# Key pooling a slot pair earlier, and pooled scores issued right behind the local scores, in a fused attention and MLP kernel

## The chip, the cores and the metric

One Trainium2 chip, one core. The metric is the device time of one execution in microseconds (us). TensorE (PE) multiplies, VectorE (DVE) and ScalarE (ACT) work elementwise and reduce, GpSimd (POOL) helps with elementwise work, and SyncE's queue (SPq) issues nearly all DMAs.

## What is computed

Attention over q, k, v of shape (4, 8, 576, 64), then two MLPs on 2304 tokens of width 512. Cut to what matters:

```python
q_d, k_d, v_d = means over groups of 4 tokens        # 144 pooled tokens
out_up = repeat(softmax(q_d @ k_d.T / 8) @ v_d, 4)   # pooled attention
s = where(abs(i - j) < 4, q @ k.T / 8, -1e9)         # local band
x = out_up + softmax(s) @ v                          # (2304, 512)
h = x @ w_in;  x = (h * clip(h + 3, 0, 6) / 6) @ w_out
out = max(x @ w1, x @ w2, x @ w3) @ moe2_w_out
```

## The kernel before

**Work.** The 32 heads are 16 *pairs* of heads, n = 0 to 15, of 128 partitions each. Pairs 0 to 3 go through a first stage of their own, which the change does not touch. Pairs 4 to 15 are *streamed*: their work is spread between the matmuls of the first MLP. That MLP runs in 80 *steps* (5 chunks of tokens by 16 slices of the hidden width); every fp32 product is three matmuls (lines L891, L892, L893) on high and low halves. A step s holds `hidden` (12 matmuls, `bank<-xs,w`) of a step ahead, and `add_out(s)` (12 matmuls, `bank<-gs,w`). Between them lie VectorE and ScalarE work: `gate_relu` (ACT L1337), `gate` (DVE L1712), `gate_high` (ACT L1343) and `gate_low` (DVE L1719).

**The order.** Every engine has its own queue, filled in the order of the program text and worked strictly in that order; waits are on semaphores. Each step has two *slots*, 2s and 2s + 1, and each engine's function `attend(slot)` issues what the streamed pairs have in that slot. A table written by hand gives each pair its first slot:

```python
FIRST = {4: 0, 5: 7, 6: 14, 7: 21, 8: 30, 9: 38, 10: 46, 11: 54, 12: 62, 13: 70, 14: 78, 15: 86}
STAGES = (0, 1, 2, 5, 6)
```

So pair n, first slot a, has: in slot a on DVE `turn_k` (L1574, transposes the keys from `k_blocks` to `kT_a`), `pool_q` (L1546) and `pool_k` (L1556), which sum groups of four into `qd_a` and `kd_a`; in a + 1 on PE `scores_local` (L953, 20 matmuls recorded as 40) and on DVE `mask_local` (L1588, two instructions), `max_local` (L1596), `sub_local` (L1603); in a + 2 on PE `scores_down` (L970, 4 matmuls recorded as 8) and on DVE `max_down` and the sums; in a + 3 the pooled sums; in a + 4 DVE turns the queries of the next pair (`turn_q`, L1566); in a + 5 PE transposes the probabilities (`turn_local` L983, `turn_down` L997); in a + 6 PE multiplies with the values (L1008, L1031) and DVE adds the results into `x` (`put_x`, L1670).

On PE a step is: hidden of a later step, `attend(2s)`, `add_out(s)`, `attend(2s + 1)`. On DVE: `gate(s + 1)`, `attend(2s)`, `gate_low(s + 1)`, `attend(2s + 1)`. Ten streamed pairs have an even first slot, so their local scores stand in an odd slot, behind `add_out`; pairs 5 and 7 have an odd one, and their local scores stand between `hidden` and `add_out`.

**Banks and waits around the change.** All streamed pairs use the same three PSUM banks and the same `qT_a`, `kT_a`, `qd_a`, `kd_a`. `scores_local` writes banks `ba` and `bb`; `mask_local` reads both out of PSUM into `lp_a`, one instruction a bank, each of which raises `s_madd`; `scores_down` writes the same two banks and so waits on both:

```python
pe.wait_ge(s_pool, 2 * n + 2)                  # both poolings of pair n
pe.wait_ge(s_madd, 2 * (n - PAIRS) + 2)        # both banks read by mask_local
```

`turn_k(n)` waits for the keys' four DMAs, for `scores_local` of pair n - 1 (`s_sl`) and for both poolings of pair n - 1 (`s_pool`). The keys are loaded by SyncE in its own fixed order; `load_k(n)` waits for `turn_k(n - 1)`.

Of the kernel before, what the change touches and what calls it, by code (L numbers as in the profile page):

```python
# [61 lines left out]
def attention_moe_kernel(  # L62
# [18 lines left out]
    PAIRS = H // 2  # L81
    NP = B * PAIRS
# [100 lines left out]
    STAGES = (0, 1, 2, 5, 6)  # L183

    def at_slot(slot):

        return [(n, slot - a) for n, a in FIRST.items() if 0 <= slot - a <= STAGES[4]]
# [8 lines left out]
    def splits_of(slot):  # L196
        found = [EARLY[slot]] if slot in EARLY else []
        late = [(n // PAIRS, n // PAIRS, n % PAIRS) for n, a in FIRST.items() if slot == a + STAGES[4]]
        return found, late
# [56 lines left out]
    with ExitStack() as ctx:  # L256
# [76 lines left out]
        def land(n):  # L333
            return (land_a, land_b, land_c, land_d)[n] if n < PAIRS else land_s
# [5 lines left out]
        def tiles(n):  # L340
            return work_b if n == 1 else work_c if n == 2 else work_a
# [544 lines left out]
        def _(pe):  # L886
# [42 lines left out]
            def scores_local(n):  # L929
                t = tiles(n)  # L930

                if n < PAIRS:
                    pe.wait_ge(s_cqk, 4 * n + 4)
                else:
                    pe.wait_ge(s_turn, 2 * (n - PAIRS) + 2)

                    pe.wait_ge(s_x, 2 * n)
                if n < PAIRS:

                    pe.wait_ge(s_mb, 5)  # L940
                    pe.wait_ge(s_idb, 1)
                    for x in range(2):
                        for h, dst in enumerate((t.ba, t.bb)):
                            rows = slice(h * KW, (h + 1) * KW)
                            mm(dst[x * KW:(x + 1) * KW, 0:TPH * KW], identb[rows, rows],
                               maskb[rows, x].rearrange("p t w -> p (t w)"), start=True, stop=False,
                               skip_group_check=True)
                for i in range(TPH):
                    for x in range(2):
                        for h, dst in enumerate((t.ba, t.bb)):  # L950
                            a = QW * tile_of(h, x, i)
                            rows = slice(h * D, (h + 1) * D)
                            mine = mm(dst[x * KW:(x + 1) * KW, i * KW:(i + 1) * KW], t.qT[rows, a:a + KW],  # L953
                                      t.kT[rows, a:a + KW], start=n >= PAIRS, stop=True, skip_group_check=True)
                mine.then_inc(s_sl, 1)

            def scores_down(n):
                t = tiles(n)

                pe.wait_ge(s_pool, 2 * n + 2)  # L960


                if n < PAIRS:
                    pe.wait_ge(s_lsub, n + 1)
                else:
                    pe.wait_ge(s_madd, 2 * (n - PAIRS) + 2)
                for i in range(2):
                    for h, dst in enumerate((t.ba, t.bb)):
                        rows = slice(h * D, (h + 1) * D)
                        mine = mm(dst[0:DT, i * SD:(i + 1) * SD], t.qd[rows, i * DT:(i + 1) * DT],  # L970
                                  t.kd[rows, :], start=True, stop=True)
                mine.then_inc(s_sd, 1)

            def turn_local(n):
                t = tiles(n)
                lp = t.lp[:].rearrange("p h t w -> p (h t w)")

                pe.wait_ge(s_lnorm, n + 1)

                pe.wait_ge(s_dexp, n + 1)  # L980
                for i in range(TPH):
                    dst = t.ba[:, i * P:(i + 1) * P] if i < 4 else t.l4
                    mine = nc.tensor.transpose(dst, lp[:, i * P:(i + 1) * P], ident[:])  # L983
                    if i == 3:
                        mine.then_inc(s_tl, 1)

            def turn_down(n):
                t = tiles(n)

                pe.wait_ge(s_dnorm, n + 1)  # L990
                for h, dst in enumerate((t.d0, t.d1)):
                    if h and narrow(n):

                        pe.wait_ge(s_cl, 2 * n + 1)
                    for kt in range(2):
                        for qt in range(2):
                            mine = nc.tensor.transpose(dst[:, kt * SD + qt * DT:kt * SD + (qt + 1) * DT],  # L997
                                                       t.dp[:, h, qt, kt * DT:(kt + 1) * DT], ident[0:DT, 0:DT])
                mine.then_inc(s_td, 1)

            def values_down(n):
                t, to = tiles(n), land(n)

                pe.wait_ge(s_cd, n + 1)
                pe.wait_ge(s_vd, n + 1)
                for kt in range(2):
                    for h in range(2):
                        mine = mm(t.pd[h * D:(h + 1) * D], t.vd[:, kt, h * D:(h + 1) * D],  # L1008
                                  to.dT[:, h, kt, :], start=(kt == 0), stop=(kt == 1), skip_group_check=True)
                mine.then_inc(s_pvd, 1)  # L1010
# [25 lines left out]
            def attend(slot):  # L1036
                for n, i in at_slot(slot):
                    if i == STAGES[1]:
                        scores_local(n)
                    if i == STAGES[2]:  # L1040
                        scores_down(n)
                    if i == STAGES[3]:
                        turn_local(n)
                        turn_down(n)
                    if i == STAGES[4]:
                        values_down(n)
                        values_local(n)
# [488 lines left out]
        def _(dve):  # L1536
# [12 lines left out]
            def pool_k(n):  # L1549
                t = tiles(n)  # L1550

                if n < PAIRS:
                    dve.wait_ge(s_cqk, 4 * n + 4)
                else:
                    dve.wait_ge(s_turn, 2 * (n - PAIRS) + 2)
                vec.tensor_reduce(t.kd[:], t.kT[:, HALO:HALO + S].rearrange("p (n f) -> p n f", f=FACTOR),  # L1556
                                  AX, ALU.add).then_inc(s_pool, 1)

            def turn_q(n):

                to, t = land(n), tiles(n)

                dve.wait_ge(to.s_q, 32 + 64 * (n - PAIRS + 1))
                dve.wait_ge(s_sl, n)
                dve.wait_ge(s_pool, 2 * n)
                vec.transpose(t.qT[:, 0:S], q_blocks[:].rearrange("p n d -> p (n d)")).then_inc(s_turn, 1)  # L1566

            def turn_k(n):
                to, t = land(n), tiles(n)

                dve.wait_ge(to.s_k, 32 + 64 * (n - PAIRS + 1))
                dve.wait_ge(s_sl, n)
                dve.wait_ge(s_pool, 2 * n)
                vec.transpose(t.kT[:, HALO:HALO + S], k_blocks[:].rearrange("p n d -> p (n d)")).then_inc(s_turn, 1)  # L1574
# [100 lines left out]
            def split_low(c, b, p):  # L1675
                lo, hi, at = part(c, b)

                dve.wait_ge(s_xh, SPLIT_NO[(c, b, p)])
                vec.tensor_tensor(xs1[c % 2][:, 1, p, at:at + hi - lo], x[:, p, lo:hi],
                                  xs1[c % 2][:, 0, p, at:at + hi - lo].bitcast(F32), ALU.subtract).then_inc(s_xl, 1)  # L1680

            def attend(slot):
                early, late = splits_of(slot)
                for one in early:
                    split_low(*one)
                for n, i in at_slot(slot):
                    if i == STAGES[0]:
                        turn_k(n)
                        pool_q(n)
                        pool_k(n)  # L1690
                    if i == 4 and n + 1 < NP:
                        turn_q(n + 1)
                    if i == STAGES[1]:
                        mask_local(n)
                        max_local(n)
                        sub_local(n)
                    if i == STAGES[2]:
                        max_down(n)
                        scale_max(n)
                        inverse_local(n)  # L1700
                    if i == STAGES[2] + 1:
                        inverse_down(n)
                    if i == STAGES[4]:
                        put_x(n)
                for one in late:
                    split_low(*one)
# [303 lines left out]
```

## Time and profile before

| | us |
|---|---|
| median of 3 runs (769.42 to 769.51) | 769.44 |
| the profiled execution, its own time | 769.99 |
| span of its profile | 768.2 |
| TensorE busy | 753.4 |
| VectorE busy | 436.2 |

The profile is of one execution. Its span is 1.8 us shorter than that execution's own time, which is 0.55 us above the median. TensorE's busy time counts the stretch in which at least one matmul is in flight, and ends of matmuls are modelled; for what TensorE could do more, the starts of its instructions and its idle stretches say more than the busy share.

### The profile page before, as it was taken

What the parts mean: (1) busy time and instruction counts of PE and PEld (TensorE: products, weight loads), DVE (VectorE), ACT (ScalarE), POOL (GpSimd) and SP (SyncE); (2) the same over time, 40 slices, a digit from 0 to 9 for tenths busy, and PEclk for the clock granted to TensorE, in tenths of its full rate; (3) what the DMA queues carried; (4) which work ended last, traced back from release to release, by engine and by line L of the source; (5) the groups of instructions that cost most, each with busy time, mean ns of one, the idle gap of its engine ahead of it and who ended that gap; (6) DMA issues with size and microseconds to landing.
All of it is one profiled execution on the core that took longest, in us unless ns stands there. A gap on an engine that the chain in (4) does not pass through costs nothing.

```text
span 768.2 us, 13345 instructions
## 1 busy us (share of the span) xinstructions
PE 753.4 (98%) x5238; PEld 667.9 (87%) x5238; DVE 436.2 (57%) x828; ACT 287.1 (37%) x627; POOL 212.2 (28%) x269
## 2 busy tenths in 40 slices
PE   7899999999999999999999999999999999999998
PEld 5667878878787778878999999999989999899996
DVE  6778566466546654663446746266671655535650
ACT  5745555343333334333435435223241222412211
POOL 4957765322022112201157640022200111011110
PEclk9999999999999999999999999999999999999999
DMA  9986533222321430201437885787014750137202
GB/s 191 193 235 152 105 59 64 49 80 55 65 39 26 119 64 21 46 19 55 178 129 281 323 317 188 283 318 280 6 41 141 271 192 1 56 127 282 98 4 80
DMA packets 123851, 100.48 MB, mean 131 GB/s; under 512 B 89996, under 2 KB 108428, under 8 KB 123788
## 3 DMA queue, kind: packets, MB, share of 16 engines
q1 hardware_dynamic: 120236, 98.75, 42.4%
q10 hardware_dynamic: 3552, 0.89, 0.7%
q8 instruction: 41, 0.67, 0.4%
q14 instruction: 22, 0.18, 0.1%
HBM read 73.66 MB, written 25.95 MB: 130 GB/s over the span
## 4 chain that ended last, share of the span: by engine, by line
PE 87%; DVE 4%; POOL 4%; ACT 2%; DMA 2%; issue 1%; ACTq 0%; SPq 0%; POOLq 0%; DVEq 0%
PE bank L891 28%; PE bank L892 27%; PE bank L893 27%; DMA t_scratch<-pl 2%; PE bank L1031 1%; PE bank L1008 1%; PE bank L953 1%; PE bank L997 1%; PE bank L983 1%; PE bank L970 1%; POOL pl L854 1%; POOL dp_a L790 1%; POOL w L798 1%; ACTq L1401 0%; DVE rg L1712 0%
## 5 line engine op out<-in xcount | busy, mean ns | idle before, releaser
L893 PE MATMUL bank<-xo,wt 128*128 128x384 f32 x378 | 126.3, 334 | 0.0
L891 PE MATMUL bank<-xo,wt 128*128 128x384 f32 x378 | 126.3, 334 | 0.0
L892 PE MATMUL bank<-xo,wt 128*128 128x384 f32 x378 | 126.3, 334 | 0.0
L891 PE MATMUL bank<-xs,w 128*128 128x512 f32 (+1 forms) x320 | 120.7, 377 | 1.6 <-POOL w L798 0.7
L891 PE MATMUL bank<-gs,w 128*128 128x512 f32 (+1 forms) x320 | 120.3, 376 | 0.9 <-DVE y L1726 0.5
L1712 DVE SCALAR_TENSOR_TENSOR rg<-rg,bank 128x512 f32<-128x512 f32 (+1 forms) x80 | 50.6, 633 | 122.4 <-ACT rg L1337 122.0
L893 PE MATMUL bank<-xs,w 128*128 128x512 f32 (+1 forms) x320 | 117.8, 368 | 0.0
L892 PE MATMUL bank<-gs,w 128*128 128x512 f32 (+1 forms) x320 | 117.7, 368 | 0.0
L892 PE MATMUL bank<-xs,w 128*128 128x512 f32 (+1 forms) x320 | 117.7, 368 | 0.0
L893 PE MATMUL bank<-gs,w 128*128 128x512 f32 (+1 forms) x320 | 117.6, 368 | 0.0
L1337 ACT ACTIVATE rg<-bank,half 128x512 f32<-128x512 f32 (+1 forms) x80 | 51.6, 644 | 150.1 <-PE bank L893 150.0
L1719 DVE TENSOR_TENSOR gs<-rg,gs 128x512 fp32r<-128x512 f32 (+1 forms) x80 | 62.3, 779 | 33.0 <-ACT gs L1343 32.8
L891 PEld LDWEIGHTS bank<-xo,wt 128*128 128x128 f32 x378 | 70.9, 188 | 0.1
L892 PEld LDWEIGHTS bank<-xo,wt 128*128 128x128 f32 x378 | 70.9, 188 | 0.1
L893 PEld LDWEIGHTS bank<-xo,wt 128*128 128x128 f32 x378 | 70.9, 188 | 0.0
L891 PEld LDWEIGHTS bank<-xs,w 128*128 128x128 f32 x320 | 60.1, 188 | 11.3 <-issue 1.7
L891 PEld LDWEIGHTS bank<-gs,w 128*128 128x128 f32 x320 | 60.0, 188 | 11.1 <-issue 2.3
L893 PEld LDWEIGHTS bank<-xs,w 128*128 128x128 f32 x320 | 60.1, 188 | 7.8
L893 PEld LDWEIGHTS bank<-gs,w 128*128 128x128 f32 x320 | 60.1, 188 | 7.8
L892 PEld LDWEIGHTS bank<-xs,w 128*128 128x128 f32 x320 | 60.1, 188 | 6.7
L892 PEld LDWEIGHTS bank<-gs,w 128*128 128x128 f32 x320 | 60.1, 188 | 6.6
L1343 ACT ACTIVATE gs<-rg 128x512 fp32r<-128x512 f32 (+1 forms) x80 | 47.0, 588 | 46.3 <-DVE rg L1712 46.3
(252 smaller groups left out, 1124.4 us busy)
## 6 DMA issues: line engine op xcount, KB each, us to landing
wt<-t_scratch SPq DMA_DIRECT2D x19, 1792.0 KB, 7.7
t_scratch<-ph SPq DMA_DIRECT2D x9, 896.0 KB, 3.6
t_scratch<-pl SPq DMA_DIRECT2D x9, 896.0 KB, 5.9
b_raw<-in_moe_w_dram SPq DMA_DIRECT2D x9, 512.0 KB, 4.0
xr<-x_scratch SPq DMA_DIRECT2D x3, 1536.0 KB, 11.0
out_dram<-o_sb SPq DMA_DIRECT2D x18, 256.0 KB, 2.0
w_raw<-in_moe_w_in_dram SPq DMA_DIRECT2D x16, 256.0 KB, 4.0
w_raw<-in_moe_w_out_dram SPq DMA_DIRECT2D x16, 256.0 KB, 5.6
```

The source lines that it names most:

```text
L790: mine = g.tensor_tensor(dp[:, a:b], dp[:, a:b], t.dinv[:, a:b].unsqueeze(2).to_broadcast([DT, b - a, SD]), ALU.mult)
L798: mine = g.tensor_tensor(w1[:, f, 1, 2 * i:2 * i + 2], w1_raw[f][:, 2 * i:2 * i + 2], w1[:, f, 0, 2 * i:2 * i + 2].bitcast(F32), ALU.subtract)
L854: g.tensor_tensor(low[:, o], pl_sum[b % 2][:, o], high[:, o].bitcast(F32), ALU.subtract).then_inc(s_tl2, 1)
L891: mm(dst, w[0], m[0], start=start, stop=False, skip_group_check=True)
L892: mm(dst, w[0], m[1], start=False, stop=False, skip_group_check=True)
L893: return mm(dst, w[1], m[0], start=False, stop=stop, skip_group_check=True)
L953: mine = mm(dst[x * KW:(x + 1) * KW, i * KW:(i + 1) * KW], t.qT[rows, a:a + KW], t.kT[rows, a:a + KW], start=n >= PAIRS, stop=True, skip_g ...
L970: mine = mm(dst[0:DT, i * SD:(i + 1) * SD], t.qd[rows, i * DT:(i + 1) * DT], t.kd[rows, :], start=True, stop=True)
L1337: fn(gated(s), hidden_bank(s)[:, 0:n], ACT.Relu, bias=half[:, 0:1], scale=1.0 / 6.0).then_inc(s_relu, 1)
L1343: fn(gs[:, s % 2, 0, 0:n], gated(s), ACT.Copy).then_inc(s_gh, 1)
L1712: vec.scalar_tensor_tensor(out=gated(s), in0=gated(s), scalar=1.0, in1=hidden_bank(s)[:, 0:n], op0=ALU.min, op1=ALU.mult).then_inc(s_g, 1)
L1719: vec.tensor_tensor(gs[:, s % 2, 1, 0:n], gated(s), gs[:, s % 2, 0, 0:n].bitcast(F32), ALU.subtract).then_inc(s_gl, 1)
```

## The change

Two edits, both in which slot something is issued. On PE, `scores_down(n)` moves from slot a + 2 to slot a + 1, directly behind `scores_local(n)`. On DVE, `turn_k` and `pool_k` of pair n + 1 move from that pair's own first slot to slot a + 5 of pair n; pair 4, which has no streamed pair ahead, keeps them in its first slot. `pool_q` stays. No instruction, tile, bank or wait is added or taken away.

```diff
--- before.py
+++ after.py
@@ -1037,7 +1037,6 @@
                 for n, i in at_slot(slot):
                     if i == STAGES[1]:
                         scores_local(n)
-                    if i == STAGES[2]:
                         scores_down(n)
                     if i == STAGES[3]:
                         turn_local(n)
@@ -1685,11 +1684,15 @@
                     split_low(*one)
                 for n, i in at_slot(slot):
                     if i == STAGES[0]:
-                        turn_k(n)
+                        if n == PAIRS:
+                            turn_k(n)
+                            pool_k(n)
                         pool_q(n)
-                        pool_k(n)
                     if i == 4 and n + 1 < NP:
                         turn_q(n + 1)
+                    if i == 5 and n + 1 < NP:
+                        turn_k(n + 1)
+                        pool_k(n + 1)
                     if i == STAGES[1]:
                         mask_local(n)
                         max_local(n)
```

What it makes of the queues, first TensorE at pair 10 (slots 47 and 48). Before, the local scores are followed by `hidden` (three of its twelve rows stand here):

```order
L893 MATMUL bank<-gs,w_49 128x512
L953 MATMUL bank<-kT_a,qT_a 64x64 [waits s_x,s_turn]
L953 MATMUL bank<-kT_a,qT_a 64x64 x19
L891 MATMUL bank<-xs_1_67,w_49 128x512 [waits s_g]
L892 MATMUL bank<-xs_1_67,w_49 128x512
L893 MATMUL bank<-xs_1_67,w_49 128x512
```

and the pooled scores (L970) come after the twelfth of these, ahead of `add_out`:

```order
L893 MATMUL bank<-xs_1_67,w_49 128x512
L970 MATMUL bank<-kd_a,qd_a 72x144 [waits s_madd,s_pool]
L970 MATMUL bank<-kd_a,qd_a 72x144 x3
L891 MATMUL bank<-gs,w_49 128x512 [waits s_gl]
L892 MATMUL bank<-gs,w_49 128x512
```

Now they come between the local scores and `hidden`:

```order
L893 MATMUL bank<-gs,w_49 128x512
L953 MATMUL bank<-kT_a,qT_a 64x64 [waits s_x,s_turn]
L953 MATMUL bank<-kT_a,qT_a 64x64 x19
L970 MATMUL bank<-kd_a,qd_a 72x144 [waits s_madd,s_pool]
L970 MATMUL bank<-kd_a,qd_a 72x144 x3
L891 MATMUL bank<-xs_1_67,w_49 128x512 [waits s_g]
L892 MATMUL bank<-xs_1_67,w_49 128x512
L893 MATMUL bank<-xs_1_67,w_49 128x512
```

The group L970, with its waits on `s_madd` and `s_pool`, has moved up past twelve matmuls, which are now queued behind it. At pairs 5 and 7 the twelve are those of `add_out`.

VectorE from slot 5 of pair 9 to slot 0 of pair 10 (`qT_a`, `kT_a` are the turned queries and keys, `qd_a`, `kd_a` the pooled ones, `rg` and `gs` the gate's tiles). Before:

```order
L1719 TENSOR_TENSOR gs<-rg_72,gs 128x512
L1712 SCALAR_TENSOR_TENSOR rg_73<-rg_73,bank 128x512
L1670 TENSOR_TENSOR x<-bank,qd_a 128x232
L1670 TENSOR_TENSOR x<-bank,qd_a 128x228
L1670 TENSOR_TENSOR x<-bank,qd_a 64x116 x2
L1679 TENSOR_TENSOR xs_0_69<-x,xs_0_69 128x384
L1719 TENSOR_TENSOR gs<-rg_73,gs 128x512
L1712 SCALAR_TENSOR_TENSOR rg_72<-rg_72,bank 128x512
L1574 STREAM_TRANSPOSE kT_a<-k_blocks 128x576
L1546 TENSOR_REDUCE qd_a<-qT_a 128x144
L1556 TENSOR_REDUCE kd_a<-kT_a 128x144
L1719 TENSOR_TENSOR gs<-rg_72,gs 128x512
```

and now, where the line numbers are those of the changed file (L1573 is `turn_k`, L1555 `pool_k`, L1545 `pool_q`, L1715 `gate`, L1722 `gate_low`):

```order
L1722 TENSOR_TENSOR gs<-rg_72,gs 128x512
L1573 STREAM_TRANSPOSE kT_a<-k_blocks 128x576
L1555 TENSOR_REDUCE kd_a<-kT_a 128x144
L1715 SCALAR_TENSOR_TENSOR rg_73<-rg_73,bank 128x512
L1669 TENSOR_TENSOR x<-bank,qd_a 128x232
L1669 TENSOR_TENSOR x<-bank,qd_a 128x228
L1669 TENSOR_TENSOR x<-bank,qd_a 64x116 x2
L1678 TENSOR_TENSOR xs_0_69<-x,xs_0_69 128x384
L1722 TENSOR_TENSOR gs<-rg_73,gs 128x512
L1715 SCALAR_TENSOR_TENSOR rg_72<-rg_72,bank 128x512
L1545 TENSOR_REDUCE qd_a<-qT_a 128x144
L1722 TENSOR_TENSOR gs<-rg_72,gs 128x512
```

`turn_k` and `pool_k` of pair 10 have moved from behind the second gate to in front of the first; between that gate and the `gate_low` ahead of pair 10's mask only `pool_q` is left. The queues of SyncE, ScalarE and GpSimd keep their order.

## Rows read from the trace of the kernel before

**Rows 1.** Page, part 1: busy time, share of the span and instructions of each engine
```profile
span 768.2 us, 13345 instructions
...
PE 753.4 (98%) x5238; PEld 667.9 (87%) x5238; DVE 436.2 (57%) x828; ACT 287.1 (37%) x627; POOL 212.2 (28%) x269
```

**Rows 2.** Windows: busy us (x instructions) of PE, PEld, DVE, ACT, POOL; PEclk, DMA, GB/s
```profile
8.00:10.00 2.00, 1.21 (x48) 1.14 (x49) 1.63 (x3) 0.74 (x3) 0.00 (x0) 1.00 1.35 218
65.00:345.00 280.00, 279.52 (x2197) 223.50 (x2197) 167.06 (x324) 113.76 (x269) 83.95 (x109) 1.00 0.29 61
```

**Rows 3.** TensorE, pair 10, timeline: start us, length us, line, operation, out<-in
```profile
204.64 0.81 PE L953 MATMUL bank<-kT_a,qT_a 64*64 64x64 f32 x40
205.38 0.50 PE L891 MATMUL bank<-xs,w 128*128 128x512 f32 x1
...
208.01 0.39 PE L893 MATMUL bank<-xs,w 128*128 128x512 f32 x1
208.33 0.71 PE L970 MATMUL bank<-kd_a,qd_a 64*72 64x144 f32 x8
208.97 0.50 PE L891 MATMUL bank<-gs,w 128*128 128x512 f32 x1
```

**Rows 4.** VectorE, pair 10, timeline, the same columns
```profile
203.36 0.77 DVE L1574 STREAM_TRANSPOSE kT_a<-k_blocks 128x576 f32<-128x576 f32 x1
204.05 0.71 DVE L1546 TENSOR_REDUCE qd_a<-qT_a 128x144 f32<-128x576 f32 x1
204.68 0.74 DVE L1556 TENSOR_REDUCE kd_a<-kT_a 128x144 f32<-128x576 f32 x1
205.34 0.69 DVE L1719 TENSOR_TENSOR gs<-rg,gs 128x512 fp32r<-128x512 f32 x1
205.94 0.89 DVE L1588 TENSOR_TENSOR lp_a<-bank,mask 128x320 f32<-128x320 f32 x2
```

**Rows 5.** ScalarE, pair 10, timeline
```profile
203.48 0.63 ACT L1343 ACTIVATE gs<-rg 128x512 fp32r<-128x512 f32 x1 [0.76 <-DVE rg L1712]
```

**Rows 6.** Timeline, all engines, end of pair 11: TensorE releases VectorE
```profile
248.29 0.92 PE L1031 MATMUL bank<-lT_a,v_band_a 64*64 64x58 f32 x40
...
249.34 0.70 DVE L1670 TENSOR_TENSOR x<-bank,qd_a 128x232 f32<-128x232 f32 x2 [0.18 <-PE bank L1031]
```

**Rows 7.** Timeline, all engines, first stage: VectorE releases TensorE's L970
```profile
16.01 0.48 DVE L1622 TENSOR_TENSOR lp_b<-bank,lnm_b 128x320 f32<-128x320 f32 x1
...
16.64 0.71 PE L970 MATMUL bank<-kd_b,qd_b 64*72 64x144 f32 x8 [0.65 <-DVE lp_b L1622]
```

**Rows 8.** Timeline, all engines, pair 5, local scores and their mask
```profile
75.58 0.50 PE L891 MATMUL bank<-gs,w 128*128 128x512 f32 x1
75.67 0.69 DVE L1712 SCALAR_TENSOR_TENSOR rg<-rg,bank 128x512 f32<-128x512 f32 x1 [1.24 <-ACT rg L1337]
...
76.28 0.88 DVE L1588 TENSOR_TENSOR lp_a<-bank,mask 128x320 f32<-128x320 f32 x2
```

**Rows 9.** Timeline, all engines, pair 4: its mask, and the two waits after it
```profile
52.58 0.50 PE L891 MATMUL bank<-gs,w 128*128 128x512 f32 x1
...
53.09 0.88 DVE L1588 TENSOR_TENSOR lp_a<-bank,mask 128x320 f32<-128x320 f32 x2
...
63.36 0.69 PE L997 MATMUL bank<-ident,dp_a 72*72 72x72 f32 x8 [0.71 <-POOL dp_a L790]
...
64.74 0.50 PE L891 MATMUL bank<-xs,w 128*128 128x512 f32 x1 [0.68 <-POOL w L798]
```

**Rows 10.** TensorE's waits: line waited for: us in total, times, longest
```profile
PE bank L891 <- DVE y L1726: 0.5, 2, 0.2
```

**Rows 11.** Keys of pair 9, tile k_blocks, window 157:162: issues, and time to landing
```profile
L550 SPq DMA_DIRECT2D k_blocks<-in_k_dram x4: 497/598/2157, 157.2 to 160.7; - x4
...
DMA to landing us min/median/max: 2.9/3.8/4.8
```

**Rows 12.** VectorE, timeline, step 17
```profile
169.16 0.69 DVE L1712 SCALAR_TENSOR_TENSOR rg<-rg,bank 128x512 f32<-128x512 f32 x1 [4.41 <-ACT rg L1337]
```

## The prediction

> **What bounds the kernel now.** I read the page's busy times first, then windows, then the waits of TensorE, then timelines around single pairs. TensorE is busy 753.4 of 768.2 us [rows 1]. An average over stages could hide slack where the change acts, so the windows matter more: from 65 to 345 us, which holds eleven of the twelve streamed pairs, TensorE is busy 279.52 of 280.00 us at full granted clock [rows 2]. So 0.48 us is all that it idles there, and any wait put into its queue lengthens the kernel by its own length. VectorE is busy 167 of the same 280 us: it has room, but what counts is when, within a step, it does its work.
>
> Pair 10 shows the pattern. The local scores run from 204.64 to 205.45, the next matmul starts at 205.38, and matmuls of `hidden` follow each other at (208.01 - 205.38) / 11 = 0.24 us. The pooled scores start at 208.33 and the matmul behind them at 208.97 [rows 3]. They wait for nothing, because VectorE read the banks out (L1588, 205.94 to 206.83 [rows 4]) while TensorE did `hidden`. That cover is what the first edit takes away.
>
> **Edit 1: pooled scores behind the local scores.** They write the two banks that the local scores have just filled, and must wait until both instructions of `mask_local` have read them. So TensorE stands still from the end of the local scores until VectorE has noticed it, done both instructions, and told TensorE. The terms, for pair 10:
> - TensorE to VectorE: in rows where VectorE stood idle, 249.34 - (248.29 + 0.92) = 0.13 us [rows 6].
> - both mask instructions: 0.89 us [rows 4].
> - VectorE to TensorE, into this same group L970: 16.64 - (16.01 + 0.48) = 0.15 us [rows 7].
> - pooled scores until the next matmul starts: 208.97 - 208.33 = 0.64 us [rows 3].
>
> `hidden` then starts at 205.45 + 0.13 + 0.89 + 0.15 + 0.64 = 207.26 instead of 205.38: 1.88 us later. At its old place the group is gone: 208.97 - 208.01 = 0.96 us between neighbours becomes 0.24, which gives back 0.72. Net: **1.16 us for a pair**. Queued behind the waiting group are the twelve matmuls of `hidden` and everything after; ScalarE and VectorE wait for these, and TensorE waits for them only a step later, so the shift is passed on but not enlarged.
>
> **Edit 2: the keys' work a slot pair earlier.** The 0.13 holds only if VectorE is free when the local scores end. Before it is not: turn, two poolings and `gate_low` run without a gap from 203.36 to the mask's start at 205.94, 0.49 us after the scores' end [rows 3, 4]. With `turn_k` and `pool_k` gone from there (0.77 + 0.74), `pool_q` can end near 204.1, `gate_low` can start when ScalarE's half is there, at 203.48 + 0.63 = 204.11 [rows 5], and ends near 204.8, ahead of 205.45. So the second edit pays 0.36 of the wait that the first one makes. This holds for the nine pairs with even first slots from pair 6 on: 9 x 1.16 = **10.4 us**.
>
> At pairs 5 and 7 the local scores follow `hidden` directly. VectorE's `gate`, which needs that `hidden`, runs 75.67 to 76.36 and the mask starts at 76.28 [rows 8]; nothing moved helps there. 76.28 + 0.88 + 0.15 + 0.64 = 77.95 against 75.58, less 0.72: 1.65 us each, **3.3 us**.
>
> Pair 4 keeps its keys' work in place, so its mask ends at 53.97 as before. 53.97 + 0.15 + 0.64 - 52.58 - 0.72 = 1.46 us. But TensorE stands still twice soon after, 0.71 us for the pooled probabilities from GpSimd and 0.68 for MLP weights from GpSimd [rows 9]. Both hang on a chain VectorE, ScalarE, GpSimd that starts with this mask and not with TensorE, so it stays where it is and the 1.39 us are absorbed: **0.1 us** is left.
>
> Two waits of `add_out` on VectorE's copy of `y`, 0.5 us together, stand at pairs 8 and 12 [rows 10], where the copy follows mask, maximum and subtraction in VectorE's queue. There `add_out` now starts some 0.8 us later and the mask 0.36 us earlier, which is more than the 0.24 us that each waited: **-0.5 us**.
>
> What the moved work costs at its new place: 1.5 us on VectorE in slot 5 ahead of a gate. The tightest keys are those of pair 9, queued behind the store of `y`: last issue at 160.7, landing at most 4.8 us later, so 165.5 [rows 11]. Turn and pooling would be done at 167.0, and the next gate waits for ScalarE until 169.16 after 4.41 us of idleness [rows 12]. Nothing, then, while that idle time covers it; without the cover, up to 1.5 us a pair. The keys' DMAs keep their place on SyncE's queue and their wait for the turn ahead of them is met earlier; the four issues of a pair are the same, and GpSimd's queue is unchanged: nothing. Past 345 us all loads and sums start from the last pair's result, so they shift as a whole.
>
> **Sum:** 10.4 + 3.3 + 0.1 - 0.5 = 13.3 us on the profiled execution, 769.99 to 783.3. That execution was 0.55 us above the median of the runs, so the median should go from 769.44 to **782.7 us**.
>
> **Rivals.**
>
> *VectorE stays late.* If `gate_low`, or a `split_low` behind it, ends after the local scores in spite of the lighter queue, the mask starts as before: 206.83 + 0.15 + 0.64 - 205.38 - 0.72 = 1.52 us a pair, twelve pairs 18.2 us with nothing absorbed, 787.6. For it: in every pair the mask now follows its forerunner without idle time. Against it: the row of ScalarE leaves 0.6 us of room. This is also the upper end of the wait itself. 12 in 100.
>
> *Late keys or gates.* The moved turn waits for keys in slot 5, VectorE's queue stands, and the gate behind it comes late for TensorE. It decides from the point where keys land more than 2.1 us later than in rows 11 and 12 (167.0 against 169.16). At most 1.5 us each at some pairs on top of the forecast: about 786. 5 in 100.
>
> *The clock.* TensorE would stand still for some 1.2 us twelve times. In the window from 8 to 10 us it was busy only 1.21 of 2.00 us, and the granted clock stayed at 1.00 [rows 2], the level of 2.4 GHz. If instead each wait let it fall to 1.2 GHz for one `hidden`, its eleven intervals of 0.24 would double: 2.6 us each time, 32 us in all, 814. The Trainium skill, "TensorE: Matmul & The Clock Gate", section "A second HAM failure mode: psum-queue depth-cycling", describes such a thing: frequent micro-idles between groups of matmuls make the clock swing between its two levels. By that rule this rival would come out; the trace does not agree so far, but it has no row with as many regular pauses. 2 in 100, outside the range.
>
> *Not slower.* What would have to be so: the time in which TensorE waits is time that it lacks anyway, because VectorE or ScalarE sets the pace of a step, and the relief of VectorE pulls the steps together. Then only the savings count: the pooled scores next to the local ones could save up to 0.08 us a pair (0.72 freed, 0.64 taken), 1.0 us, and the 1.9 us of waits named above go: between 766.5 and 769.4, say 768. It decides from about 1.2 us of TensorE idle time a pair; there is 0.48 us in 280 [rows 2]. The same holds if the change did not do what it says, but the queues show that it does. 4 in 100, half of it faster, half the same.
>
> **How the numbers follow.** The forecast has 77 in 100. Its own bounds are narrow, since each term has a row: if VectorE picked up pairs 5 and 7 at once, 1.0 us less; if modelled ends and the restart after a pause are off by 0.2 us a pair, 2.4 us either way. That gives 779.5 at the low end. The high end takes in the first two rivals: 788. About 0.2% is what a measurement of this kernel can tell from no change, that is 1.5 us: faster 0.02, same 0.02, slower 0.96.
>
> **What would show it.** In the profile after: L970 behind L953 in all streamed pairs, with an idle time of about 1.2 us in front, released by `mask_local`, 12 to 15 us in the list of TensorE's waits; TensorE idle for some 14 us between 65 and 360 us; the mask starting 0.1 to 0.2 us after the local scores at nine pairs and 0.6 us at pairs 5 and 7; the waits for GpSimd after pair 4 and for `y` gone; busy times of all engines as before; the clock at 1.00 throughout. It is wrong if TensorE waits at L970 for under 0.8 us, if these waits add up and the time does not follow them, or if VectorE idles in slot 5 for keys and TensorE then waits for a gate.

## The result and the profile after

The changed kernel took 786.89 us, median of 4 runs (785.2 to 789.4), against 769.48 us for the kernel before on the same chip: a ratio of 1.021, 95% interval 1.0194 to 1.0226. On a second chip it was 786.52 us (5 runs) against 771.33 us (17 runs): 1.0205, 1.0186 to 1.0224. The forecast was 782.7 us, in a range of 779.5 to 788.0.

Part of the spread is not the change's. In some executions of both kernels the granted clock of TensorE falls to its lower level once or twice in the first stage, ahead of all changed code. The kernel before takes up to some 3 us longer in such executions, by their mean clocks. (The longest run of the changed kernel, 789.40 us at a mean clock of 0.991, has no profile; where its clock fell is not known.) Runs whose mean granted clock is 1.00 agree much better: 769.5 to 770.2 us before, 785.20 and 785.26 us after. Where two runs are compared below, *at full clock* means these. The change costs **15.7 us** at full clock (785.20 against the 769.48 above); the forecast had 13.3.

The page of the profiled execution (786.31 us); the span is 16.3 us longer. TensorE's busy time is 2.6 us longer than before [rows 1] and VectorE's 12.2 us, of which 9.2 are in `gate_low` (48 of 128x512, 1082 ns on average instead of 891):

```profile
span 784.5 us, 13345 instructions
...
PE 756.0 (96%) x5238; PEld 670.1 (85%) x5238; DVE 448.4 (57%) x828; ACT 286.6 (37%) x627; POOL 211.1 (27%) x269
```

TensorE's waits: line, what it waited for, us in total, times, longest.

```profile
PE bank L970 <- DVE lp_a L1587: 14.7, 12, 1.7
...
PE bank L891 <- DVE gs L1722: 2.0, 10, 0.2
```

The wait that the prediction named is there twelve times, with 14.7 us. The waits for `y` [rows 10] and the 0.71 us in front of L997 at pair 4 [rows 9] are gone. New, and not forecast, are the ten waits of L891 for `gate_low` (L1722 in the changed file). One of them lies at 49 us, ahead of pair 4, and stands in the profile of the second edit alone too; the other nine belong to pair 6 and pairs 8 to 15, 0.21 us each.

Windows: busy us of PE, PEld, DVE, ACT, POOL, then PEclk. Here TensorE idles 14.9 us in 294, where it idled 0.48 in 280 [rows 2], at a clock of 1.00. The first window is an instance of the lower clock in the first stage: 0.66 on average.

```profile
8.00:10.00 2.00, 1.25 (x44) 1.21 (x44) 1.41 (x2) 0.70 (x3) 0.00 (x0) 0.66 1.36 207
66.00:360.00 294.00, 279.12 (x2193) 223.24 (x2192) 177.85 (x321) 111.62 (x260) 82.31 (x108) 1.00 0.28 58
```

Pair 10 on TensorE, and VectorE around it; columns as in the timelines of before:

```profile
212.64 0.81 PE L953 MATMUL bank<-kT_a,qT_a 64*64 64x64 f32 x40
214.55 0.71 PE L970 MATMUL bank<-kd_a,qd_a 64*72 64x144 f32 x8 [1.10 <-DVE lp_a L1587]
215.20 0.50 PE L891 MATMUL bank<-xs,w 128*128 128x512 f32 x1
```

```profile
211.35 0.74 DVE L1545 TENSOR_REDUCE qd_a<-qT_a 128x144 f32<-128x576 f32 x1
212.14 0.69 DVE L1722 TENSOR_TENSOR gs<-rg,gs 128x512 fp32r<-128x512 f32 x1
213.52 0.89 DVE L1587 TENSOR_TENSOR lp_a<-bank,mask 128x320 f32<-128x320 f32 x2 [0.69 <-PE bank L953]
```

The local scores end at 213.45; the mask starts at 213.52, where VectorE has been idle for 0.69 us (before it was busy until the mask [rows 4]); the mask ends at 214.41 and the pooled scores start at 214.55. From the start of the local scores to the next large matmul it is 215.20 - 212.64 = 2.56 us, before 0.74 [rows 3]: 1.82 us more.

At the place that the pooled scores have left, between this `hidden` and `add_out`, TensorE now flows on without a stop:

```profile
217.83 0.39 PE L893 MATMUL bank<-xs,w 128*128 128x512 f32 x1
218.05 0.39 PE L891 MATMUL bank<-gs,w 128*128 128x512 f32 x1
```

The new wait comes one step later, in front of the next `add_out`. TensorE, ScalarE, GpSimd and VectorE there:

```profile
223.27 0.39 PE L893 MATMUL bank<-xs,w 128*128 128x512 f32 x1
223.86 0.50 PE L891 MATMUL bank<-gs,w 128*128 128x512 f32 x1 [0.21 <-DVE gs L1722]
224.20 0.39 PE L892 MATMUL bank<-gs,w 128*128 128x512 f32 x1
```

```profile
218.25 0.69 ACT L1336 ACTIVATE rg<-bank,half 128x512 f32<-128x512 f32 x1 [6.15 <-PE bank L893]
...
220.63 0.38 ACT L1268 ACTIVATE dp_a<-bank,dnm_a 72x144 f32<-72x144 f32 x1 [1.06 <-DVE dnm_a L1580]
...
221.97 0.20 ACT L1268 ACTIVATION_READ_ACCUMULATOR dp_a<-bank,dnm_a 72x1 f32 x1
222.06 0.63 ACT L1342 ACTIVATE gs<-rg 128x512 fp32r<-128x512 f32 x1
```

```profile
221.85 1.41 POOL L780 TENSOR_TENSOR lp_a<-lp_a,linv_a 128x320 f32<-128x320 f32 x2 [17.49 <-DVE linv_a L1645]
```

```profile
218.98 0.69 DVE L1715 SCALAR_TENSOR_TENSOR rg<-rg,bank 128x512 f32<-128x512 f32 x1 [2.85 <-ACT rg L1336]
219.58 0.81 DVE L1631 TENSOR_REDUCE dnm_a<-bank 72x2 f32<-72x288 f32 x2
...
222.73 1.08 DVE L1722 TENSOR_TENSOR gs<-rg,gs 128x512 fp32r<-128x512 f32 x1 [0.95 <-ACT gs L1342]
```

The same `gate_low` and `add_out` before:

```profile
212.91 1.07 DVE L1719 TENSOR_TENSOR gs<-rg,gs 128x512 fp32r<-128x512 f32 x1 [0.96 <-ACT gs L1343]
214.54 0.39 PE L891 MATMUL bank<-gs,w 128*128 128x512 f32 x1
```

`add_out` starts at 223.86 instead of 223.50: it waits for `gate_low` (222.73 to 223.81). That waits for `gate_high` (L1342), which stands in ScalarE's queue behind the exponentials of the pooled scores (L1268, until 222.17), and these behind the gate and VectorE's maximum (L1631). The chain starts with the `hidden` in front of the old place. From its last matmul to the end of `gate_low` it takes 223.81 - 217.83 = 5.98 us, before 213.98 - 208.01 = 5.97. What has become shorter is TensorE's own way: from that matmul to the `add_out` of the next step it was 214.54 - 208.01 = 6.53 us, with the pooled scores in it. The first matmul behind a wait or behind matmuls of another tile shape also has 0.34 us to the next one instead of 0.23, so the wait costs 0.36 + 0.11 = 0.47 us.

In this place `gate_low` takes 1.08 us, before as now; where GpSimd stands idle it takes 0.69. GpSimd works beside it for 0.53 us (L780, which normalises the local probabilities). The 0.39 us that it takes longer are as much as the wait. No run takes GpSimd's work away, so that the one makes the other is not shown.

Around pair 4, TensorE meets only one of the two waits of before:

```profile
64.52 0.67 PE L997 MATMUL bank<-ident,dp_a 72*72 72x72 f32 x8
65.64 0.50 PE L891 MATMUL bank<-xs,w 128*128 128x512 f32 x1 [0.46 <-POOL w L798]
```

The distance from the local scores of pair 4 to those of pair 5 is 22.97 us, before 23.00: what the pause there (1.44 us) costs is absorbed. The other distances say what each pair pays. The columns behind *after* are runs of the next section (*both* is third bank and early six together):

| local scores of pair to pair | before | after | keys only | scores only | no wait | third bank | early six | both |
|---|---|---|---|---|---|---|---|---|
| 4 to 5 | 23.00 | 22.97 | 23.04 | 23.03 | 23.03 | 22.99 | 23.04 | 23.01 |
| 5 to 6 | 23.74 | 25.24 | 23.72 | 25.24 | 23.99 | 24.72 | 25.22 | 24.72 |
| 7 to 8 | 29.16 | 30.68 | 29.16 | 30.66 | 29.43 | 30.16 | 30.68 | 30.16 |
| 8 to 9 | 26.74 | 27.89 | 26.44 | 28.30 | 27.21 | 27.40 | 27.94 | 27.40 |
| 10 to 11 | 26.44 | 27.90 | 26.44 | 28.30 | 27.21 | 27.40 | 27.40 | 26.90 |

### The profile page after: what moved, and what is told of

Read it like the earlier page. It is cut to its first block, busy times and chain, and to the rows that moved or that the text cites. A ratio compares the mean times of both kernels' runs of the same rounds, so it can differ in the third digit from the quotient of the medians.

```text
span 784.5 us, 13345 instructions
## 1 busy us (share of the span) xinstructions
PE 756.0 (96%) x5238; PEld 670.1 (85%) x5238; DVE 448.4 (57%) x828; ACT 286.6 (37%) x627; POOL 211.1 (27%) x269
## 4 chain that ended last, share of the span: by engine, by line
PE 80%; DVE 7%; ACT 5%; POOL 4%; DMA 2%; issue 1%; ACTq 0%; SPq 0%; POOLq 0%; DVEq 0%
PE bank L891 25%; PE bank L893 24%; PE bank L892 24%; ACT dp_a L1268 2%; DMA t_scratch<-pl 2%; DVE gs L1722 2%; DVE rg L1715 1%; PE bank L1031 1%; DVE lp_a L1587 1%; ACT rg L1336 1%; PE bank L1008 1%; PE bank L953 1%; PE bank L970 1%; ACT gs L1342 1%; DVE dnm_a L1631 1%
## 5 line engine op out<-in xcount | busy, mean ns | idle before, releaser
L891 PE MATMUL bank<-xo,wt 128*128 128x384 f32 x378 | 126.3, 334 | 0.0
L891 PE MATMUL bank<-gs,w 128*128 128x512 f32 (+1 forms) x320 | 120.5, 377 | 2.3 <-DVE gs L1722 2.0
L891 PE MATMUL bank<-xs,w 128*128 128x512 f32 (+1 forms) x320 | 120.4, 376 | 1.1 <-POOL w L798 0.5
L1715 DVE SCALAR_TENSOR_TENSOR rg<-rg,bank 128x512 f32<-128x512 f32 (+1 forms) x80 | 50.6, 632 | 123.8 <-ACT rg L1336 123.7
L1722 DVE TENSOR_TENSOR gs<-rg,gs 128x512 fp32r<-128x512 f32 (+1 forms) x80 | 71.0, 887 | 31.1 <-ACT gs L1342 30.6
L891 PEld LDWEIGHTS bank<-gs,w 128*128 128x128 f32 x320 | 60.0, 188 | 14.8 <-DVE gs L1722 6.2
L891 PEld LDWEIGHTS bank<-xo,wt 128*128 128x128 f32 x378 | 70.9, 188 | 0.1
L891 PEld LDWEIGHTS bank<-xs,w 128*128 128x128 f32 x320 | 60.1, 188 | 11.3 <-issue 2.7
L780 POOL TENSOR_TENSOR lp_a<-lp_a,linv_a 128x320 f32<-128x320 f32 x28 | 19.7, 725 | 175.5 <-DVE linv_a L1645 175.5
```

Of the source, the lines that this page charges most:

```text
L780: mine = g.tensor_tensor(lp[:, a:b], lp[:, a:b], t.linv[:, a:b].unsqueeze(2).to_broadcast([P, b - a, KW]), ALU.mult)
L891: mm(dst, w[0], m[0], start=start, stop=False, skip_group_check=True)
L1715: vec.scalar_tensor_tensor(out=gated(s), in0=gated(s), scalar=1.0, in1=hidden_bank(s)[:, 0:n], op0=ALU.min, op1=ALU.mult).then_inc(s_g, 1)
L1722: vec.tensor_tensor(gs[:, s % 2, 1, 0:n], gated(s), gs[:, s % 2, 0, 0:n].bitcast(F32), ALU.subtract).then_inc(s_gl, 1)
```

## Experiments

Expectations stand as they were recorded before each run. Edits are shown against the changed kernel where nothing else is said.

### The changed kernel again

> The changed kernel once more. Its four times spread from 785.2 to 789.4 us, against 0.6 us for the kernel before, and the slower ones had a mean clock below 1. Theory A (chance of the start): the change costs 15.7 us at full clock, and what lies above 785.2 is a stretch at the lower clock in the first stage, ahead of all changed code; then such stretches stand before 45 us of the span, and the kernel before should show one now and then too. Theory B (the pauses): the twelve pauses make the clock fall; then stretches at the lower clock stand between 52 and 360 us, behind pauses, in some runs. Time by both: median 785 to 788.

Measured: 786.52 us (785.26 to 788.64, 5 runs), before on this chip 771.33 (769.61 to 772.70, 17 runs). In its profile the clock is below 1.00 only between 8 and 12 us (0.57 on average) and 1.00 from 12 us on. The kernel before, which had run four times without such a stretch, was now, by its mean clocks, below the upper level in most runs: 771 to 772.7 us mostly at mean clocks of 0.993 to 0.998, against 769.6 to 769.7 at 0.998 to 1.000. Theory A holds in this profile: pauses of 1.1 to 1.65 us did not move the clock, and what lay above 785.2 us came with the start.

### Each edit alone

The first edit alone; the hunk on VectorE is not made:

```diff
                     if i == STAGES[1]:
                         scores_local(n)
-                    if i == STAGES[2]:
                         scores_down(n)
```

> Edit 1 alone: pooled scores behind the local ones, keys turned and pooled in their own first slot as before. Theory: the mask then starts as late as before (0.49 us behind the local scores at most pairs, about 0.9 and 1.1 at pairs 6, 9 and 13) instead of 0.07, so nine pairs wait 0.42 to 1.0 us longer, 5.2 us in all: 790 to 791 at full clock, and the waits of L970 on the mask add up to about 20 us instead of 14.7. Rival: the second edit does nothing for the wait (something else than VectorE's queue sets it): the same time as the changed kernel, 785 to 788.

Measured: 791.65 us (790.63 to 793.89), 790.6 at full clock: 5.4 us above the changed kernel. The waits add up as forecast:

```profile
PE bank L970 <- DVE lp_a L1587: 19.7, 12, 2.0
```

So the second edit does what it is for: it takes 5 us out of the wait that the first one makes. This profile held something else, at pair 6, where the pause was 1.90 us:

```profile
101.00 0.81 PE L953 MATMUL bank<-kT_a,qT_a 64*64 64x64 f32 x40
103.72 0.75 PE L970 MATMUL bank<-kd_a,qd_a 64*72 64x144 f32 x8 [1.90 <-DVE lp_a L1587]
104.39 0.79 PE L891 MATMUL bank<-xs,w 128*128 128x512 f32 x1
104.99 0.63 PE L892 MATMUL bank<-xs,w 128*128 128x512 f32 x1
105.41 0.63 PE L893 MATMUL bank<-xs,w 128*128 128x512 f32 x1
```

```profile
102.20:105.70 3.50, 1.98 (x11) 1.60 (x12) 3.14 (x5) 0.00 (x0) 2.52 (x4) 0.80 0.87 167
105.70:110.00 4.30, 4.30 (x16) 3.37 (x16) 0.30 (x1) 1.03 (x2) 0.00 (x0) 0.77 0.17 19
```

Behind the pause the matmuls start 0.42 us apart instead of 0.23, and the windows' clock (PEclk 0.80 and 0.77) is below 1.00: part of `hidden` ran at the lower level, though TensorE had been busy until the pause. The distance from pair 6 to 7 was 27.54 us there. It is not the length alone: in the same profile pauses of 1.92 us at pair 9 and 2.05 us at pair 13 left the clock at 1.00.

The second edit alone, run twice:

```diff
                     if i == STAGES[1]:
                         scores_local(n)
+                    if i == STAGES[2]:
                         scores_down(n)
```

> Edit 2 alone: keys turned and pooled in slot 5 of the pair ahead, pooled scores in their old place. Theory: the cost of the change is all in edit 1; here nothing waits more, and the two waits of add_out for the copy of y (0.5 us in the list, some 0.8 us by starts) become shorter or go: 768.6 to 769.4. Rival: the moved work delays a gate in slot 5, or its keys come late: above 770, with TensorE waiting for a gate or VectorE for k_blocks.

> Edit 2 alone once more, to tell 0.1% from nothing. At full clock it ran in 768.7 to 768.9 against 769.6 to 769.7 of the kernel before, as the two waits for the copy of y are gone. If that is so, its fastest run lies 0.6 to 1.0 us below the fastest of the kernel before again; the medians differ by less than 0.2% either way. Rival: no difference at all, fastest runs within 0.3 us.

Measured: 770.67 us (12 runs) against 771.33 (17), ratio 0.9994, 0.9983 to 1.0005; and 770.48 (12) against 771.19 (17), 0.9994, 0.9981 to 1.0008. At full clock the fastest runs were 768.72 and 768.53 us against 769.65 and 769.52 (one of before, at 0.998, had 769.61), and over both chips eight such runs average 769.0 against 769.7 for nine of before. By medians it is the same time; the 0.7 us at full clock are what the table shows, two distances of 26.74 us that became 26.44, and they are less than 0.2%. TensorE's wait for `y` is not in its list any more, and none for a gate or for keys in slot 5 has come. **The cost of the change comes from its first edit alone; the second makes that cost smaller.**

### The wait taken away

```diff
-                    pe.wait_ge(s_madd, 2 * (n - PAIRS) + 2)
...
-                    for h, dst in enumerate((t.ba, t.bb)):
-                        rows = slice(h * D, (h + 1) * D)
-                        mine = mm(dst[0:DT, i * SD:(i + 1) * SD],
+                    for h, dst in enumerate(pairs_of):     # both in the third bank
+                        rows = slice(h * D, (h + 1) * D) if n < PAIRS else slice(0, D)
+                        at = 1 if n >= PAIRS and h else i
+                        mine = mm(dst[0:DT, at * SD:(at + 1) * SD],
```

> The changed kernel with the wait on the mask taken away by taking away its cause: the pooled scores of streamed pairs go to the third bank, which nothing reads then. Part of the computation is changed: all four pooled matmuls of a streamed pair take the first head's queries and keys (one of the four results is written twice, the second head's pooled scores are not computed), so that they fit one bank. Four matmuls, the same reductions and exponentials after them. Theory: the 14.7 us of waits at L970 go; what stays is that the freed place between hidden and add_out gives back less than 0.72 us, since add_out then waits for gate_low (0.37 us by starts at ten places, 3 to 4 us in all), and up to 2 us as the four matmuls of one row group overlap less: 772 to 777. Rival: it is regrouping or the clock that costs, not the wait: 782 or more.

Measured: 777.82 us (776.34 to 778.43), 776.34 and 777.24 at full clock. The wait for the mask is gone; the waits for `gate_low` are all there:

```profile
PE bank L891 <- DVE gs L1724: 2.0, 10, 0.2
```

```profile
207.26 0.81 PE L953 MATMUL bank<-kT_a,qT_a 64*64 64x64 f32 x40
208.00 1.20 PE L970 MATMUL bank<-kd_a,qd_a 64*72 64x144 f32 x8
209.13 0.50 PE L891 MATMUL bank<-xs,w 128*128 128x512 f32 x1
```

The group takes 209.13 - 208.00 = 1.13 us, where 0.64 was enough for two heads in two banks; the four matmuls are now of one head and in one bank, and which of the two makes them slower is not separated. By the distances a pair costs 27.21 - 26.44 = 0.77 us: 1.13 added, 0.83 freed (0.72, and the 0.11 us of a first matmul less), and 0.47 of waiting for the gate. With the wait it was 1.46. So the pause is the larger part of the cost and the gate's chain the smaller one, and the chain's part is there without the pause.

### The exponentials a slot earlier

```diff
-                    if i == STAGES[2]:
+                    if i == STAGES[1]:      # ScalarE
                         exp_local(n)
                         exp_down(n)
...
                         sub_local(n)        # VectorE
-                    if i == STAGES[2]:
                         max_down(n)
                         scale_max(n)
+                    if i == STAGES[2]:
                         inverse_local(n)
```

> The changed kernel with maximum of the pooled scores and both exponentials one slot earlier (slot a + 1 instead of a + 2), where VectorE and ScalarE stand idle while TensorE does hidden. Theory: the new waits of add_out for gate_low (ten, 0.37 us by starts each) come from ScalarE's queue, in which gate_high stands behind the exponentials of slot a + 2, since the pooled scores no longer take 0.72 us of TensorE's time in front of add_out; with the exponentials gone from there they go: distances of local scores 27.53 instead of 27.90 us, 3.7 us in all, some 781.5 at full clock. Rival: they come from VectorE's own queue or from the relu, gate chain itself, and stay: 785.3 at full clock.

Measured: 787.41 us (786.08 to 787.91), no gain. The forecast of 781.5 us was missed: the mechanism was right and the balance wrong. The nine waits for `gate_low` are gone and the distance from pair 10 to 11 is 27.39 us, half a microsecond less. But 4 to 5 is 24.60, 5 to 6 is 26.33 and 7 to 8 is 31.77 us: elsewhere something was behind the exponentials. At pair 4 it is a `gate_relu`, whose `gate` the next `hidden` waits for:

```profile
61.67 0.47 PE L891 MATMUL bank<-xs,w 128*128 128x512 f32 x1 [1.80 <-issue]
```

```profile
59.81 0.37 ACT L1268 ACTIVATE dp_a<-bank,dnm_a 72x144 f32<-72x144 f32 x1
...
60.17 0.68 ACT L1336 ACTIVATE rg<-bank,half 128x512 f32<-128x512 f32 x1
60.88 0.69 DVE L1715 SCALAR_TENSOR_TENSOR rg<-rg,bank 128x512 f32<-128x512 f32 x1 [2.18 <-ACT rg L1336]
```

`gate_relu` (60.17) starts when the last exponential lets it, `gate` follows and ends at 61.57, and TensorE, which has stood still for 1.80 us, starts at 61.67. At pairs 8 and 12 it is ScalarE's copies of `y`, for which TensorE waits 0.27 us at pair 8. At pairs 5 and 7, which lose 1.1 us each, TensorE waits 0.76 and 0.78 us for MLP weights from GpSimd:

```profile
90.89 0.50 PE L891 MATMUL bank<-xs,w 128*128 128x512 f32 x1 [0.76 <-POOL w L798]
```

There `gate_high` stood behind the exponentials. `gate_low`, VectorE's sums and reciprocals, and GpSimd's normalisation followed late, and the weights stand behind that in GpSimd's queue: the normalisation started 9.04 us after the local scores of pair 5, in the changed kernel 6.82. Pair 6 had gained (24.69 us to pair 7, against 25.20). The next run leaves all these out, pair 6 too:

```diff
-                    if i == STAGES[2]:
+                    if i == STAGES[1 if n in (9, 10, 11, 13, 14, 15) else 2]:
```

> As the run with maximum and exponentials one slot earlier, but for six pairs only (9, 10, 11, 13, 14, 15). There it took 0.5 us a pair off; at pair 4 it held up a gate_relu that hidden waits for (1.6 us more), at pairs 8 and 12 the copies of y (0.5 us each) and at pair 6 something of that size. Theory: the gain is real and the other pairs gave it back; with six pairs the distances between local scores are 27.4 us where 27.9 stood, 3.0 us less in all: 782 to 782.6 at full clock. Rival: the gain of one pair is lost at the next, time as the changed kernel, 785.2 at full clock.

Measured: 784.31 us (783.90 to 784.67), with no run at full clock; the fastest had 0.998. So the forecast for full clock, 782 to 782.6, is not met by any run, while the rival's 785.2 is above all four. The five distances that start at pairs 9, 10, 11, 13 and 14 are 27.40 us, as forecast, the others those of the changed kernel. Pair 15 has no pair behind it; from its local scores to its last product (L1031) it is 18.16 us instead of 18.67. On ScalarE the exponentials are over when the relu's input comes, and `gate_high` follows the gate after its usual 0.76 us:

```profile
217.55 0.38 ACT L1268 ACTIVATE dp_a<-bank,dnm_a 72x144 f32<-72x144 f32 x1 [0.19 <-DVE dnm_a L1580]
...
218.99 0.68 ACT L1336 ACTIVATE rg<-bank,half 128x512 f32<-128x512 f32 x1
220.43 0.63 ACT L1342 ACTIVATE gs<-rg 128x512 fp32r<-128x512 f32 x1 [0.76 <-DVE rg L1716]
```

The profiled execution's clock was 0.993. The gain of six times 0.5 us is seen in these distances; against the changed kernel's medians, 786.5 and 786.9, the time is 2.2 to 2.6 us lower, with the start's spread in it.

### A bank that needs no wait for one head

```diff
+                    if n >= PAIRS and (i, h) == (0, 1):
+                        pe.wait_ge(s_madd, 2 * (n - PAIRS) + 1)
+                    for dst in (((t.ba if n < PAIRS else t.bc), t.bb)[h],):
...
-                for h, src in enumerate((t.ba, t.bb)):      # mask_local
+                for h, src in ((1, t.bb), (0, t.ba)):
```

The maximum and the exponentials read the third bank for the first head in the same way.

> The changed kernel, but the first head's pooled scores go to the third bank, which needs no wait, and the second head's wait for one mask instruction, which now reads that bank first. Theory (the wait is the two mask instructions and the way there and back): the pause ends 0.41 us earlier and the first head's matmuls lie inside it, so 0.5 to 0.6 us less a pair, 778.5 to 779.5 at full clock. Rival (a pause has a fixed price, however long): no more than 1 us faster than the changed kernel, 784 or more.

Measured: 780.92 us (779.63 to 783.11), 779.92 at full clock, 5.3 us below the changed kernel and 0.4 above the forecast's range. The pause has no fixed price.

```profile
209.56 0.81 PE L953 MATMUL bank<-kT_a,qT_a 64*64 64x64 f32 x40
210.30 1.39 PE L972 MATMUL bank<-kd_a,qd_a 64*72 64x144 f32 x8
211.62 0.50 PE L891 MATMUL bank<-xs,w 128*128 128x512 f32 x1
```

From the local scores to the next large matmul it is 211.62 - 209.56 = 2.06 us instead of 2.56.

With all exponentials early:

> Both edits of the two runs before together. If the two costs are separate, the gains add up: 785.3 - 3.7 - 6.3 = 775.3 at full clock, still above the kernel before. If they share a cause, less than 8 us of gain.

Measured: 782.86 us (781.85 to 783.88), 782.30 at full clock: slower than the third bank alone, and far from the forecast of 775.3, for the reasons found above. The distances from pairs 4, 5 and 7 are 24.60, 26.33 and 31.78 us, each 1.6 us more than with the third bank alone. At pair 4 TensorE stood still for 2.30 us here, and the clock stayed at 1.00:

```profile
60.83 0.47 PE L891 MATMUL bank<-xs,w 128*128 128x512 f32 x1 [2.30 <-issue]
```

With the six early pairs:

> Third bank for the first head's pooled scores, and the six early pairs. Theory: gains add up: 779.6 (third bank alone, at nearly full clock) less 3.0: 776.3 to 777. It stays above the kernel before, since the pause for one mask instruction is left: distances of 26.9 against 26.44 us. Rival: no addition, 779 or more.

Measured: 777.36 us (777.01 to 778.41), ratio to before 1.0084, 1.0065 to 1.0102. The gains add up (26.90 us from pair 10 to 11), and 0.46 us a pair are left: no version with the pooled scores in this place beat the kernel before.

### A longer pause

```diff
-                    pe.wait_ge(s_madd, 2 * (n - PAIRS) + 2)
+                    pe.wait_ge(s_lsub, n + 1)
```

> The changed kernel with the pooled scores waiting for sub_local, two VectorE instructions (1.7 to 1.8 us) later than the mask. Theory of the wait: every pause is 1.75 us longer, 2.85 us at most pairs; eleven to twelve pairs by 1.75 are 19 to 21 us: 804.5 to 806.5 if the clock holds. Theory of the clock (seen once, behind a pause of 1.9 us when edit 1 ran alone): behind pauses of this length the granted clock falls to its lower level for part of hidden, 1.5 us or more each time, so 3 to 18 us on top: 808 to 824, with stretches at 0.5 in the profile between 52 and 380 us. Rival to that: only the first stage has low stretches, and the one seen was chance.

Measured: 827.05 us (826.77 to 829.75), all four runs at mean clocks of 0.962 to 0.968.

```profile
PE bank L970 <- DVE lp_a L1602: 35.7, 12, 3.4
```

```profile
52.00:360.00 308.00, 274.23 (x2056) 217.92 (x2054) 166.61 (x309) 108.98 (x254) 84.71 (x112) 0.94 0.31 64
```

The waits grew by 35.7 - 14.7 = 21.0 us, as the first theory has it. The time grew by 40.5 by the medians. For the rest, TensorE around pair 12's pause of 2.82 us:

```profile
298.26 1.13 PE L970 MATMUL bank<-kd_a,qd_a 64*72 64x144 f32 x8 [2.82 <-DVE lp_a L1602]
...
299.92 0.63 PE L892 MATMUL bank<-xs,w 128*128 128x512 f32 x1
300.35 0.63 PE L893 MATMUL bank<-xs,w 128*128 128x512 f32 x1
...
302.19 0.39 PE L892 MATMUL bank<-xs,w 128*128 128x512 f32 x1
302.42 0.40 PE L893 MATMUL bank<-xs,w 128*128 128x512 f32 x1
```

Matmuls start 0.43 us apart just behind it and 0.23 us apart again from 302 us on. Windows around the pauses have a clock of 0.66 to 0.88 at eleven of the twelve pairs; at pair 8, behind an equal pause, it stayed at 1.00, and there the distance to the next pair grew by just 1.72 us (29.61 against 27.89), the pause's own extra length. TensorE had been busy without a gap for over 10 us before each pause from pair 5 on. The pauses were 2.82 us at eight pairs and 3.15 to 3.37 at pairs 4 to 7. The range of the forecast was too low at its upper end.

## Why the prediction was right, and what it mis-sized

- *TensorE sets the time, a wait in its queue adds its length.* Right: TensorE's busy time is 2.6 us longer, its idle time in the streamed pairs went from 0.48 to 14.9 us, and the time grew by 15.7 us. Without the wait 9 us of it go, though the pooled scores themselves take 0.49 us a pair longer there.
- *The pause.* 0.13 + 0.89 + 0.15 us were forecast, 0.07 + 0.89 + 0.14 measured, 1.10 us at nine pairs, and 1.65 us at pairs 5 and 7, where the gate runs first. `add_out` or `hidden` followed after 0.64 us, as forecast.
- *Edit 2 frees VectorE in time.* Right: 5.4 us by the run without it, where nine times 0.36 us from pair 10 alone gave 3.2, since pairs 6, 9 and 13 had longer queues.
- *Nothing for the moved work.* Right, by the run with that edit alone.
- *Pair 4 absorbs its pause.* Right: 22.97 against 23.00 us.
- *The waits for `y` go.* Right, with 0.30 us each by the distances.
- *"Its old place gives back 0.72."* **This is the term that was mis-sized.** It frees 0.83 us, of which 0.47 go into a wait for `gate_low`, so 0.36 come back, at nine pairs. With 0.06 us less for VectorE's start this makes 1.46 us a pair instead of 1.16, 2.7 us in all, close to the 2.4 us by which 15.7 exceeds 13.3. At pairs 5 and 7, where no such wait follows, all that was freed came back, and they paid 1.50 and 1.52 us instead of the 1.65 forecast. The sentence that failed is "the shift is passed on but not enlarged": I followed what is queued behind the waiting group, and did not ask who was covered by the group at its old place. At its old place, between the `hidden` that starts the chain and the `add_out` that ends it, it lent ScalarE and VectorE 0.7 us for relu, gate, maximum, exponentials and the two halves of the gate's output.
- *The clock* did not fall behind pauses of 1.10 to 1.65 us: seven profiles have streamed pairs with pauses up to this length, and none of them is below 1.00 between 20 and 760 us. Two of the seven hold one longer pause each, of 1.80 and 2.30 us, which left the clock at 1.00 as well. As a mechanism it is real: it appeared behind one of three pauses of 1.90 to 2.05 us, and behind eleven of twelve of 2.8 to 3.4 us. The section "A second HAM failure mode: psum-queue depth-cycling" of the Trainium skill's page "TensorE: Matmul & The Clock Gate" has frequent micro-idles between groups of matmuls swing the clock. The profiles here agree for the longest pauses (11 of 12) and not for the short ones (none).
- The median of 786.9 lies another 1.7 us above the runs at full clock. In the profiles that is the first stage's clock. The four runs of before had, by their times of 769.42 to 769.98 us, no such stretch, which was luck, as the later ones show.
- The forecast's range held the result through its upper end of 788.0, which was set for two rivals that did not come out. The terms themselves gave 782.7.

## What to carry to other kernels

Before an operation is moved up in the queue of the engine that sets the time, look for what it would wait on, and how long the release takes from the end of its forerunner: here 1.10 us for a read of two banks that used to lie behind twelve matmuls. Then look at the place that it leaves, since it may be the cover for a chain on other engines; where that chain is short of slack, the engine gets back less than what is freed: here 0.36 us of 0.83. And keep pauses of a busy TensorE short: 21.0 us of extra pause, in pauses of 2.8 to 3.4 us, cost 40.5 us here.

## What was not expected of the hardware

- Twelve pauses made about 1.75 us longer, to between 2.8 and 3.4 us, in a TensorE that was busy otherwise, cost 19.5 us beyond the 21.0 us of their own extra length; pauses of 1.1 us cost nothing beyond themselves (at pair 10, 0.07 + 1.10 + 0.64 us are 1.81 of the 1.82 us by which `hidden` came later). In the first stage the clock falls in some executions and not in others of one and the same kernel. The kernel before took 769.5 us at the shortest at a mean clock of 1.00, and up to 772.7 below it.
- The first large matmul behind a wait or behind matmuls of another tile shape has 0.31 to 0.34 us to the next one, the others 0.23.
- Four matmuls with 144 columns of one head, in one bank, took 1.13 us; two of each head, in two banks, took 0.64 us.
- `gate_low` took 1.08 us where GpSimd's L780 was running when it started, and 0.69 where GpSimd stood idle. In the run with six early pairs, where it starts ahead of L780, it took 0.63 us, and the two instructions of L780 took 1.73 us instead of 1.41.
